# Gated linear attention and two feed-forward layers: attention's result made in the order of the first layer's input, in products of 32 columns

## The diff under test

The result of a job is now built in PSUM in the row order of three tiles of 128 rows: two tiles hold the first 32 columns of the eight heads, the third their last 16. For this the values and the state are widened to 64 columns a head (`DV`, zeros in between), and the products of `values` have 32 output columns each: 16 products for the state, 16 for the masked scores, where there were 8 and 8. The rows of the first layer's weights are reordered to match. `x1_hi` and `x1_lo` split the result straight from PSUM into the layer's input; `y_out`, `store_y` and `load_x1` are gone. The first four jobs run in an order written out by hand, with their keys and residuals scaled on VectorE, and with buffers doubled; two weight tiles instead of four are split ahead of the layer. The other jobs are placed two iterations later. The branch that recomputes attention, which is not taken here, is adapted.

```diff
+    Q = 32
+    DV = 2 * Q
...
+    FULL = [0, 2, 1, 3, 4, 6, 5, 7]
+    REST = [0, 2, 4, 6, 1, 3, 5, 7]
...
-        def odd_set(j):
-            return j in (1, 3)
-
-        def base(j):
-            return 5 if odd_set(j) else 2
-
-        def banks_before(j):
+        def a_bank(j):
+            return 5 if j in (1, 3) else 2
+        def y_bank(j):
+            return (4, 7, 0, 1)[j] if j < B else 4
+        def a_before(j):
             if j < 2:
                 return None
             return j - 2 if j <= 4 else j - 1
+        def y_before(j):
+            if j < B:
+                return None
+            return 0 if j == B else j - 1
         def ps_k(j):
-            return ps[:, base(j), 0:NP * R].rearrange("p (n r) -> p n r", r=R)
+            return ps[:, y_bank(j), 0:NP * R].rearrange("p (n r) -> p n r", r=R)
         def ps_y(j):
-            return ps[:, base(j), :].rearrange("p (n t) -> p n t", t=C)
+            return ps[:, y_bank(j), 0:KT * C].rearrange("p (k t) -> p k t", t=C)
         def ps_a(j, par):
-            return ps[:, base(j) + 1 + par, :].rearrange("p (n t) -> p n t", t=C)
+            return ps[:, a_bank(j) + par, :].rearrange("p (n t) -> p n t", t=C)
         def ps_kv(j):
-            return ps[:, base(j) + 1, 0:NP * D].rearrange("p (n c) -> p n c", c=D)
+            return ps[:, a_bank(j), 0:NP * DV].rearrange("p (n c) -> p n c", c=DV)
+        def tokens(j):
+            return slice(C * (j % B), C * (j % B) + C)
...
-        FIRST = -PITCH * (B + 1)
-        window = {FIRST: -1}
-        for j in range(NJ):
-            window[PITCH * (j - B) if j < B else NF * (j // B - 1) + PITCH * (j % B)] = j
-
-        def job(k, after, ahead=0):
+        LATER = 2
+        FIRST = LATER - PITCH
+        window = {FIRST: B - 1}
+        for j in range(B, NJ):
+            window[NF * (j // B - 1) + LATER + PITCH * (j % B)] = j
+        def job(k, after):
             j = window.get(k - after)
-            return j + ahead if j is not None and 0 <= j + ahead < NJ else None
+            return j if j is not None and j >= B else None
+        def job_ahead(k, after, ahead):
+            j = window.get(k - after)
+            return j + ahead if j is not None and j + ahead < NJ else None
         def w_tile(k):
-            if k < 0:
-                j = window.get(k - 2)
-                return j if j is not None and j >= 0 else None
-            if k < NF - B:
-                return B + k
+            if 0 <= k < NF - 2:
+                return 2 + k
...
-            def store_y(j):
-                sp.wait_ge(s_["y_out"], j + 1)
-                for par, (lo, hi) in enumerate(PAR):
-                    rows = x1_d.rearrange("(n e d) t -> e d n t", e=2, d=D)[par]
-                    y = yb[lo:hi, j % 2, :].rearrange("p (n t) -> p n t", t=C)
-                    sp.dma_start(rows[:, :, C * j:C * j + C], y).then_inc(y_stored[j % 2], 16)
...
-            def load_x1(c):
-                for i in range(2):
-                    sp.wait_ge(y_stored[i], 16 * 2 * (B // 2) * (c + 1))
-                wait(sp, s_["h1_done"], NF * (c - 1))
-                load_chunk(x1_d, c, c % 2, xs_in[c % 2])
...
-            def y_out(j):
+            def x1_hi(j):
                 act.wait_ge(s_["y_done"], j + 1)
-                wait(act, y_stored[j % 2], 32 * (j // 2))
-                nc.scalar.activation(yb[0:R, j % 2, :], ps[0:R, base(j), :], ACT.Copy, scale=-1.0).then_inc(s_["y_out"], 1)
+                wait(act, s_["h1_done"], NF * (j // B - 1))
...
+            decay(0)
+            keys_out(0)
+            decay(1)
+            keys_out(1)
+            inverse_decay(2)
+            inverse_decay(3)
+            decay(2)
+            keys_out(2)
+            decay(3)
+            x1_hi(0)
+            keys_out(3)
+            weights_hi(0)
+            x1_hi(1)
+            inverse_decay(4)
+            x1_hi(2)
+            x1_hi(3)
+            weights_hi(1)
...
+            def first_keys(j):
+                dve.wait_ge(k_in[j % 2], 16 * (j // 2 + 1))
+                dve.wait_ge(s_["scanned"], j + 1)
+                wait(dve, s_["kT_done"], j - 1)
+                wait(dve, s_["a_done"], 2 * (j - 1))
+                nc.vector.tensor_tensor(kt[0:R, j % 2, :, :], mb[0:R, j % 2, :, :], kb[0:R, j % 2, :, :],
+                                        ALU.mult).then_inc(s_["kt_ready"], 1)
+            def first_residual(j):
+                dve.wait_ge(s_["p_ready"], j + 1)
+                nc.vector.tensor_tensor(eb[0:R, j % 2, :, :], mb[0:R, j % 2, :, :], pb[0:R, j % 2, :, :],
+                                        ALU.mult).then_inc(s_["gp_ready"], 1)
...
-                end = pc[0:R, j % 2, :].unsqueeze(2).to_broadcast([R, NP, D])
+                end = pc[0:R, j % 4, :].unsqueeze(2).to_broadcast([R, NP, DV])
...
+            def x1_lo(j):
+                dve.wait_ge(s_["xs_hi"], j + 1)
+                x = xs[:, j // B % 2, :, :, tokens(j)]
+                nc.vector.scalar_tensor_tensor(out=x[:, 1, :, :], in0=ps_y(j), scalar=-1.0, in1=x[:, 0, :, :].bitcast(F32),
+                                               op0=ALU.mult, op1=ALU.subtract).then_inc(s_["xs_split"], 1)
...
+            scan(0)
+            first_keys(0)
+            scan(1)
+            first_keys(1)
+            first_residual(0)
+            queries(0)
+            queries_refined(0)
+            first_residual(1)
+            queries(1)
+            queries_refined(1)
+            scan(2)
+            first_keys(2)
+            mask(0)
+            scan(3)
+            first_keys(3)
+            state(0)
+            first_residual(2)
+            queries(2)
+            queries_refined(2)
+            mask(1)
+            first_residual(3)
+            queries(3)
+            queries_refined(3)
+            state(1)
+            mask(2)
+            x1_lo(0)
+            x1_lo(1)
+            weights_lo(0)
+            mask(3)
+            x1_lo(2)
+            x1_lo(3)
+            state(2)
+            state(3)
+            weights_lo(1)
...
-            def scores(j):
-                was = banks_before(j)
+            def keys(j):
+                was = y_before(j)
                 pe.wait_ge(s_["kt_ready"], j + 1)
                 if j == 0:
                     pe.wait_ge(s_["const_ready"], 2)
-                    pe.wait_ge(s_["set_up"], 4)
                 if was is not None:
-                    pe.wait_ge(s_["y_out"], was + 1)
+                    pe.wait_ge(s_["xs_split"], was + 1)
                 for n in range(NP):
                     ins = nc.tensor.transpose(ps_k(j)[:, n, :], kt[0:R, j % 2, n, :], ident[0:R, 0:R])
                 ins.then_inc(s_["kT_done"], 1)
+            def scores(j):
+                was = a_before(j)
                 pe.wait_ge(s_["qt_ready"], j + 1)
                 if was is not None:
                     pe.wait_ge(s_["a_out"], 2 * (was + 1))
@@ -766,30 +860,31 @@
                         if n == NP - 1:
                             ins.then_inc(s_["a_done"], 1)
+            RESULT = [(i // 4, i % 4, FULL[i], 0) for i in range(H)]
+            RESULT += [(2, i, REST[2 * i], Q) for i in range(4)] + [(2, i, REST[2 * i + 1], Q) for i in range(4)]
             def values(j):
                 s, b = j // B, j % B
-                v = vb[:, j % 2, :]
+                v = vb[:, j % 2, :, :]
                 y = ps_y(j)
                 pe.wait_ge(v_in[j % 2], 16 * (j // 2 + 1))
                 pe.wait_ge(s_["kT_out"], j + 1)
                 if s > 0:
                     pe.wait_ge(s_["s_ready"], j - B + 1)
-                    for n in range(NP):
-                        for lo, hi in PAR:
-                            nc.tensor.matmul(y[lo:hi, n, :], st[lo:hi, b, n, :], qb[lo:hi, j % 3, n, :], start=n == 0, stop=False,
-                                             skip_group_check=True)
+                    for d, i, h, at in RESULT:
+                        n, (lo, hi) = h // 2, PAR[h % 2]
+                        nc.tensor.matmul(y[Q * i:Q * i + Q, d, :], st[lo:hi, b, n, at:at + Q], qb[lo:hi, j % 3, n, :],
+                                         start=d == 0, stop=False, skip_group_check=True, tile_position=(lo, Q * i))
                 pe.wait_ge(s_["a_out"], 2 * (j + 1))
-                for n in range(NP):
-                    for par, (lo, hi) in enumerate(PAR):
-                        head = 2 * n + par
-                        ins = nc.tensor.matmul(y[lo:hi, n, :], v[:, head * D:(head + 1) * D], am[:, j % 2, par, n, :],
-                                               start=s == 0 and n == 0, stop=True, skip_group_check=True)
+                for d, i, h, at in RESULT:
+                    ins = nc.tensor.matmul(y[Q * i:Q * i + Q, d, :], v[:, h, at:at + Q], am[:, j % 2, h % 2, h // 2, :],
+                                           start=s == 0 and d == 0, stop=True, skip_group_check=True, tile_position=(0, Q * i))
                 ins.then_inc(s_["y_done"], 1)
```

(124 more changed lines are left out.)

65 lines of the change are left out of this document (31 added, 34 removed).

## What the kernel has to compute

```python
def _attn_ref(q, k, v, f_logit):                    # (4, 8, 768, 48), f32
    B, H, S, D = q.shape
    f = 1.0 / (1.0 + np.exp(-f_logit))
    state = np.zeros((B, H, D, D), dtype=np.float32)
    y = np.zeros_like(q)
    for t in range(S):
        state = f[:, :, t, :, None] * state + np.einsum('bhd,bhe->bhde', k[:, :, t], v[:, :, t])
        y[:, :, t] = np.einsum('bhd,bhde->bhe', q[:, :, t], state)
    return y

def _moe_ref(x, w_in, w_out):                       # x (3072, 384), w_in (384, 2048), w_out (2048, 384)
    r = np.maximum(x @ w_in, 0.0)
    return (r * r) @ w_out

def _moe2_ref(x, w_in, w_out):
    h = x @ w_in
    sp = np.where(h > 20.0, h, np.log1p(np.exp(np.minimum(h, 20.0))))
    return (h * np.tanh(sp)) @ w_out

def reference(**kwargs):
    ...
    x = attn_out.transpose(0, 2, 1, 3).reshape(B * S, H * D)
    x = _moe_ref(x=x, **moe_kwargs)
    return _moe2_ref(x=x, **moe2_kwargs)
```

## Baseline

| | |
|---|---|
| time, median of 3 runs | 944.03 us (941.92 to 944.67) |
| profiled execution | 943.53 us |
| its span | 941.8 us |
| PE busy | 903.7 us (96%) |
| PEld busy | 774.1 us (82%) |
| ACT busy | 610.3 us (65%) |
| DVE busy | 572.5 us (61%) |
| POOL busy | 66.1 us (7%) |
| DMA | 58.37 MB, 20.1% of 16 engines' span on the main queue |
| chain that ended last | PE 93%, DVE 2%, ACT 1%, DMA 1% |

### One profiled run, no edit

The page is one execution under the profiler, slowest core; times in us unless marked ns, Lnnn a source line. Parts: engine busy times, 40 slices in busy tenths (PEclk is TensorE's granted clock), DMA queues, the critical chain, the costliest instruction groups (busy, mean ns, idle before and its releaser), DMA issues.

```text
span 941.8 us, 14251 instructions
## 1 busy us (share of the span) xinstructions
PE 903.7 (96%) x5248; PEld 774.1 (82%) x5248; DVE 572.5 (61%) x999; ACT 610.3 (65%) x1047; POOL 66.1 (7%) x56
## 2 busy tenths in 40 slices
PE   3579999999999999999999999999999999999998
PEld 3468888888888888878788788998999989989997
DVE  5556533434333342432233499898898898898886
ACT  4456655555555555553466788787787777777775
POOL 3312111101111110120000000000000000000000
PEclk9789999999999999999999999999999999999999
DMA  6644423222121222210223310100201101000000
GB/s 185 176 127 146 139 72 99 75 80 77 51 77 50 89 85 80 60 38 18 69 84 101 103 49 1 52 17 1 68 1 30 39 1 34 34 1 1 35 0 34
DMA packets 42730, 58.37 MB, mean 62 GB/s; under 512 B 4130, under 2 KB 27682, under 8 KB 42658
## 3 DMA queue, kind: packets, MB, share of 16 engines
q1 hardware_dynamic: 42658, 57.43, 20.1%
HBM read 43.25 MB, written 14.16 MB: 61 GB/s over the span
## 4 chain that ended last, share of the span: by engine, by line
PE 93%; DVE 2%; ACT 1%; DMA 1%; issue 1%; POOL 0%; SPq 0%; DVEq 0%; ACTq 0%
PE ps L802 43%; PE ps L853 21%; PE ps L815 20%; PE ps L785 3%; PE ps L764 3%; PE ps L779 2%; PE ps L756 1%; PE ps L792 1%; DMA xs<-x_scratch 1%; DMA work<-fkq 0%; DVE work L586 0%; DVE work L576 0%; DVE work L653 0%; DVE work L660 0%; DMA x_scratch<-work 0%
## 5 line engine op out<-in xcount | busy, mean ns | idle before, releaser
L802 PE MATMUL ps<-xs,w_hi 128*128 128x512 f32 x1152 | 364.1, 397 | 13.5 <-DVE xs L627 11.0
L802 PEld LDWEIGHTS ps<-xs,w_hi 128*128 128x128 f32 x1152 | 211.9, 188 | 57.8 <-issue 14.3
L802 PE MATMUL ps<-xs,w_lo 128*128 128x512 f32 x576 | 226.8, 394 | 0.0
L632 DVE TENSOR_TENSOR g_lo<-gb,g_hi 128x512 fp32r<-128x512 f32 x96 | 66.5, 692 | 254.6 <-ACT gb L447 254.6
L442 ACT ACTIVATE rb<-ps 128x512 f32<-128x512 f32 x96 | 57.4, 598 | 144.7 <-PE ps L802 144.7
L853 PE MATMUL ps<-w_hi,g_hi 128*128 128x384 f32 x384 | 129.4, 337 | 0.9 <-DVE g_lo L664 0.9
L853 PE MATMUL ps<-w_hi,g_lo 128*128 128x384 f32 x384 | 129.5, 337 | 0.0
L853 PE MATMUL ps<-w_lo,g_hi 128*128 128x384 f32 x384 | 128.9, 336 | 0.0
L802 PEld LDWEIGHTS ps<-xs,w_lo 128*128 128x128 f32 x576 | 108.4, 188 | 23.7
L815 PE MATMUL ps<-g_hi,w_lo 128*128 128x512 f32 x288 | 112.2, 390 | 0.0
L815 PE MATMUL ps<-g_hi,w_hi 128*128 128x512 f32 x288 | 112.2, 390 | 0.0
(11 more groups left out here) (58 smaller groups left out, 1108.1 us busy)
## 6 DMA issues: line engine op xcount, KB each, us to landing
work<-fkq SPq DMA_DIRECT2D x72, 224.0 KB, 3.8
xs<-x_scratch SPq DMA_DIRECT2D x12, 768.0 KB, 5.7
stage<-w_in SPq DMA_DIRECT2D x32, 192.0 KB, 2.4
stage<-w_out SPq DMA_DIRECT2D x32, 192.0 KB, 2.6
work<-v_tok SPq DMA_DIRECT2D x24, 192.0 KB, 3.1
x_scratch<-work SPq DMA_DIRECT2D x48, 96.0 KB, 2.0
x_scratch<-yo SPq DMA_DIRECT2D x6, 768.0 KB, 5.3
out<-work SPq DMA_DIRECT2D x24, 192.0 KB, 1.9
```

Of the source, the lines that this page charges most:

```text
L632: nc.vector.tensor_tensor(g_lo[:, t % 4, :], gb[:, t % 2, :], g_hi[:, t % 4, :].bitcast(F32), ALU.subtract).then_inc(s_["g1_ready"], 1)
L802: ins = nc.tensor.matmul(bank, w[:, f, k * P:(k + 1) * P], xs[:, half, part, k, :], start=k == 0 and i == 0, stop=k == KT - 1 and i == 2)
```

## A guess before measuring

TensorE was taken to bound the kernel nearly everywhere after the start. 20 later jobs add 39 us, the start saves 12, giving +27; 3 off for unseen overlap leaves +24 on 944: predicted 967 us, range 929 to 976.

## Measured

Change in run time: -0.96%.

| | before | after |
|---|---|---|
| time, median | 944.35 us (4 runs) | 935.35 us (4 runs, 932.96 to 935.64) |
| ratio | | 0.9904 (95% interval 0.988 to 0.9928) |
| profiled execution, its span | 943.53, 941.8 us | 935.64, 933.9 us |
| PE busy, records | 903.7 us, 5248 | 908.5 us, 5952 |
| DMA moved | 58.37 MB | 50.62 MB |

The account below looks back on a forecast made before the run.

Parts of the forecast that it names:

- That 16 products of 32 output columns take twice as long as 8 of 48: Later jobs on TensorE: state and value series both double, since four column groups overlap no more than two; +1.92 us a job.
- the sign: Whole kernel: slower, +24 us, chance 0.63; faster by over 0.3% had 0.33, within 0.3% had 0.04.
- the key-value term: Key-value products in the later jobs: 64 moving columns instead of 48 add 0.05 us to their 0.46.
- That the start gains 12 us: Start, up to the layer's first product: 8 us less without store and reload, new job order 5, less 1 for weight tiles.
- 8 and 5: Start: 8 us less without store and reload, perhaps 5 us from the new order of the first four jobs.
- That two weight tiles ready later cost 1 us: Start: two weight tiles that are ready later take 1 us off the gain from the new job order.
- That the wider key-value products cost 0.05 us a job: Key-value products, charged to each of 20 jobs: 64 moving columns instead of 48 add 0.05 us to 0.46.
- The way out on the other side: TensorE: four column groups run side by side, doubled products cost nothing more, little but the start's gain is left; 933 us, 0.33.
- the case with the greater chance: Later jobs on TensorE: doubled products cost double, so the kernel is slower, 967 us; chance 0.63.

## Afterwards

### Why the prediction was wrong

The kernel became faster, 944.35 to 935.35 us, because the first layer starts 17.1 us earlier (its first product at 35.04 instead of 52.13 us) and because the doubled number of products costs TensorE almost nothing. Of this start 8.5 us are left at the layer's last iteration: about 7 go to a late weight tile, and some 3 to 4 to attention's later jobs (0.17 to 0.22 us each, the wider key-value products above all), while 1.5 come on top, since the layer's first products no longer run at half clock behind a wait of 10 us.

**That 16 products of 32 output columns take twice as long as 8 of 48.** This step failed and turned the sign. The prediction read each product as two records that must follow each other, so that at most two products overlap, and charged 1.92 us to each of 20 jobs, with the key-value term 39 us in all. (Its last sum is a rounding off: 944 + 24 is 968.) Measured, the 16 state products took 1.00 us (8 took 1.01) and the 16 value products 1.01 us (8 took 0.91). Runs that changed nothing but the order of the products show why: by turns over four groups of 32 output columns a product takes 63 ns, by turns over two 92 ns, and with the four products of a group in a row 149 ns. The kernel then took 935.35, 953.99 and 992.75 us. Four groups do overlap, though at 2.4 and not 4 times the speed of one. In the kernel before, whose products of 48 columns alternate between two groups, a product took 126 ns in the state's series; with the two groups one after the other it took 185 ns and the kernel 966.4 us. So the old form, too, gained from taking turns, and the new one has twice the groups for twice the products. That both forms cost the same holds for these sizes: 8 x 126 ns is 16 x 63 ns. The Trainium skill, on the page "TensorE: Matmul & The Clock Gate", section "Part 3: Packing small matmuls — row/col tiling", says that products in different tiles of the array run concurrently; for groups of 32 output columns these runs agree, with 149, 92 and 63 ns.

What overlaps can be estimated from rows. In the layer, records of 512 moving columns start 0.23 us apart, 57 ns for 128 columns; the key-value records, 64 moving columns against 48, give 0.39 ns a column, 50 ns for 128. A small record of 128 moving columns every 31 ns (four groups) or 46 ns (two groups of 32) is less than that, so by this estimate products themselves overlap there. In the kernel before a record came every 57 to 63 ns, which is not less: its turns may have hidden only what lies between products, such as the load of the next weights. No run tells these two apart.

What I had for my step was the number of records and the length of a series, and both fit it: 8 products at 114 ns look the same whether two overlap because there are two groups or because there are two records. The step needed a case with more groups or another order; the trace of before had none, and I gave the step 63 in 100 all the same, with a forecast in one of two well separated outcomes.

**That the start gains 12 us.** The net was near, by luck: the lead is 10.5 us at the sixteenth of the first layer's 96 iterations, because a gain priced too low and a loss priced too low nearly cancelled. The start gained 17.1 us: 12.4 with the result landing in the layer's order, buffers doubled and fewer tiles split ahead (with the first four jobs put back in the old order the layer starts at 39.76 us and the kernel takes 938.5 us), 4.7 more by the new order. I had 8 and 5. The 1.5 us of half clock at the layer's start, which went with the wait, I had not priced at all.

**That two weight tiles ready later cost 1 us.** They cost some 7 us. With the layer starting earlier and two tiles ahead instead of four, TensorE waits 4.6 us for the third tile, whose high part comes behind job 4's decay and the first Relu and squares on ScalarE and whose low part comes behind job 4's queries on VectorE. Then it makes its next products at a granted clock of 0.50 until about 49 us, which costs 2.3 us more. With the tile split earlier the kernel takes 932.1 us, with job 4's scan and decay moved too, 928.5 us, 7.2 us under the kernel after in the same set. The second move without the first was not tried.

**That the wider key-value products cost 0.05 us a job.** They cost 0.13 (0.59 against 0.46), of which the width is 0.10: with 48 columns they take 0.49 and the kernel is 1.8 us faster. Scaling 0.46 us by 64/48 would have given 0.15. They stand in 16 of the 20 later jobs, not in all, and are most of the 2.0 us that the last 80 iterations give back.

**The way out on the other side.** The prediction named it: four groups side by side, 933 us, with a chance of 0.33. The kernel came 2.4 us from that. The mechanism of that case was right for the products; that its number fits so well owes something to the two errors at the start, which cancel. The range of 929 to 976 us held the time, since it covered both outcomes; the case with the greater chance was the wrong one.

Not settled: how the overlap grows with the groups. One product alone in its group takes 149 ns, two by turns 184 ns together, four 251 ns, some 34 ns more for each group added; what sets these steps no run shows. Nor is it shown what keeps four groups from four times the speed. A limit on how fast records can follow each other is an untested candidate: with four groups they come 31 ns apart, and the key-value records with 48 moving columns, which have far less to do, come no faster, 29 to 31 ns apart.

### What to carry to other kernels

- A series of small products is priced by how many groups of output columns its neighbours take turns over, not by its count. Splitting an output in pieces of 32 columns can be nearly free on TensorE (0.09 us for 16 more products here), if neighbours in the order lie in different groups; by turns over two groups the same products took 1.5 times as long, sorted by group 2.4 times.
- A step that decides the sign and that the profile of before fits in two ways deserves an even chance, and the number of the other way beside it.
- When a stage starts earlier, look at everything else that its first iterations need: here a tile's split, a Relu and a scan queued ahead of it cost 7 of 17 us, and moving them gave those back. Look also at the clock behind each wait: it made a wait of 4.6 us cost 6.9.

### What the runs showed of the hardware that was not expected

The granted clock reads 1.00 in the window from 0 to 35 us of the kernel after, but its products are at half speed for most of it, until about 32 us: the 32 records of the values took 1.93 us for job 0 and 1.08 us for job 3. The timeline:

```profile
17.23 1.93 PE L881 MATMUL ps<-work 128*32 128x128 f32 x32 [0.28 <-DVE work L638]
...
32.67 1.08 PE L881 MATMUL ps<-work 128*32 128x128 f32 x32
```

So in the first 32 us of this trace the recorded clock is no guide, and the length of a known product is. And a product of 48 output columns alone costs more than one of 32, 185 against 149 ns, with the same 128 moving columns.

In the trace of the kernel before with even heads first, records of two series change places in each of the 16 later jobs that have key-value products: four key-value records start before the last value record, though the program issues all value products first. The timeline:

```profile
117.71 0.29 PE L792 MATMUL ps<-work 128*48 128x48 f32 x2
117.82 0.38 PE L785 MATMUL ps<-work 128*48 128x128 f32 x2
```

The traces of the kernels before and after, and of the two reorderings of the kernel after, do not show it. Whether the engine ran them so or the profile only records them so, no run shows.
